# A rebuilt attention prelude ahead of two matmul layers: own landing buffers, four sets of PSUM banks, softmax in PSUM

## The diff under test

Only stages of the prelude and the first slots of the loop change. The 8 k, 8 v and 4 q loads of the prelude and the first three `w_out` chunks get landing buffers of their own (`early`, in places that weights fill later), and the loads are issued in a written order. Each of the four prelude tiles has its own pair of banks, the fourth being that of `h_ps`. VectorE subtracts the maxima in place in PSUM, ScalarE takes the exponentials there, and VectorE's normalisation writes P to SBUF. VectorE pools 6 heads of k instead of 4, TensorE 2 instead of 4. GpSimd pools 6 heads of v and TensorE 2; before it was GpSimd 6 and VectorE 2. ScalarE copies both halves of transposed P for tiles 0 to 2. `x_lo` is written in a stage of its own, `rest_of_x`, placed after the last normalisation. Batch 1's k has a semaphore per head, and its pooling moves partly ahead of the loop. There are 58 dummy matmuls where there were 100.

```diff
@@ -80,11 +80,13 @@
         q_wait = put("q_wait", WI + (FC - 1) * 2048, [P, NT])
 
         y_flat = y_buf[:, :, :].rearrange("p m n -> p (m n)")
-        pT = [pT0[:, :, :], y_buf[:, 0:2, :], act_buf[:, :, :]]
+        first_pT, first_prob = put("first_pT", G, [P, 2, NT]), put("first_prob", G + 4096, [P, H, SP])
+        pT = [pT0[:, :, :], y_buf[:, 0:2, :], act_buf[:, :, :], first_pT[:, :, :]]
         pair_pT = y_flat.rearrange("p (h n) -> p h n", h=H)
         prob = [prob0[:, :, :],
                 y_flat[:, 2 * NT:2 * NT + H * SP].rearrange("p (h s) -> p h s", h=H),
-                kT[:, 1, :, :, :].rearrange("p m i s -> p (m i) s")]
+                kT[:, 1, :, :, :].rearrange("p m i s -> p (m i) s"),
+                first_prob[:, :, :]]
 
         k_pool = [prob[0].rearrange("p h s -> p (h s)")[0:SP, 0:H * D]] * 2 + [pT0[0:SP, 1, :]] * (B - 2)
 
@@ -105,15 +107,20 @@
...
-        h_ps = [ctx.enter_context(nc.psum_tensor(f"h_ps{i}", [P, NT], f32))[:, :] for i in range(2)]
+        h_banks = ctx.enter_context(nc.psum_tensor("h_banks", [P, 2, NT], f32))
         y_banks = ctx.enter_context(nc.psum_tensor("y_banks", [P, 4, NT], f32))
         a_banks = ctx.enter_context(nc.psum_tensor("a_banks", [P, 2, NT], f32))
+        h_ps = [h_banks[:, i, :] for i in range(2)]
         y_ps = [y_banks[:, i, :] for i in range(4)]
-        a_ps = [a_banks[:, :, :], y_banks[:, 0:2, :], y_banks[:, 2:4, :]]
-
-
-        loaded = [sem(f"loaded{i}") for i in range(RING + KC)]
-        waiting = {"k": sem("waiting_k"), "v": sem("waiting_v"), "q": sem("waiting_q")}
+        a_ps = [a_banks[:, :, :], y_banks[:, 0:2, :], y_banks[:, 2:4, :], h_banks[:, :, :]]
+
+
+        late_chunks = ([(WI + 32768, FC // 2 + i) for i in range(H)] + [(WI, FC // 2 - 1 + i) for i in range(H)]
+                       + [(WO + 32768, 4 + i) for i in range(TPB)] + [(WO, 4 + i) for i in range(3)])
+        early = [put(f"early{i}", at + chunk * 2048, [P, NT])[:, :] for i, (at, chunk) in enumerate(late_chunks)]
+        loaded = [sem(f"loaded{i}") for i in range(RING + len(early))]
+        waiting_k = [sem(f"waiting_k{h}") for h in range(H)]
+        waiting = {"v": sem("waiting_v"), "q": sem("waiting_q")}
...
-        s_vp = {e: sem(f"s_vp_{e}") for e in ("gpsimd", "vector")}
+        s_vq, s_v_copied = sem("s_vq"), sem("s_v_copied")
+        s_vp = sem("s_vp")
...
-            return t % len(a_ps) if t < TPB else 0
+            return (3, 1, 2, 0)[t] if t < TPB else 0
...
-        for h in range(1, H):
-            at(h - 1, "pool_k", 1, h)
-        for h in range(2, H):
-            at(h + 2, "pool_v", 1, h)
+        for h, slot in enumerate((1, 3, 4, 5, 6, 6), 2):
+            at(slot, "pool_k", 1, h)
+        at(2, "split_w_in", 0, 4)
+        at(2, "split_w_out", 0, 1)
+        at(3, "clear_kT")
+        at(4, "split_w_out", 0, 2)
+        at(5, "split_w_in", 0, 5)
+        for h in range(H):
+            at(h + 4, "pool_v", 1, h)
         for t in range(TPB, TILES):
...
-        then("warm", 26)
-        for h in range(HH):
+        then("warm", 44)
+        for h in range(H):
             then("pool_k", 0, h)
+        then("transpose_k", 0)
         then("transpose_q", 0)
-        for h in range(HH, H):
-            then("pool_k", 0, h)
-        then("pool_v", 0, 0)
-        then("warm", 8)
-        then("transpose_k", 0)
+        then("scores", 0)
+        for h in range(3):
+            then("pool_v", 0, h)
         then("transpose_q", 1)
-        then("warm", 2)
-        then("scores", 0)
-        then("pool_v", 0, 1)
-        then("pool_v", 0, 2)
         then("exponentials", 0)
         then("scores", 1)
-        then("pool_v", 0, 3)
         then("transpose_q", 2)
         then("exponentials", 1)
-        for h in range(4, H):
+        then("scores", 2)
+        then("transpose_q", 3)
+        for h in range(6, H):
             then("pool_v", 0, h)
-        then("scores", 2)
         then("normalise", 0)
         then("exponentials", 2)
-        then("warm", 8)
         then("transpose_p", 0)
+        then("scores", 3)
+        then("normalise", 1)
+        for h in range(3, 6):
+            then("pool_v", 0, h)
+        then("transpose_p", 1)
+        then("exponentials", 3)
+        then("attend", 0)
         then("split_w_in", 0, 0)
-        then("normalise", 1)
-        then("warm", 14)
-        then("attend", 0)
-        then("transpose_p", 1)
-        then("split_w_in", 0, 1)
-        then("transpose_q", 3)
-        then("split_w_in", 0, 2)
         then("normalise", 2)
         then("attend", 1)
-        then("scores", 3)
+        then("transpose_p", 2)
+        then("normalise", 3)
+        then("split_w_in", 0, 1)
+        then("rest_of_x", 0)
+        then("transpose_p", 3)
+        then("attend", 2)
+        then("rest_of_x", 1)
+        then("warm", 4)
+        then("attend", 3)
+        then("rest_of_x", 2)
+        then("rest_of_x", 3)
+        then("split_w_in", 0, 2)
+        then("split_w_out", 0, 0)
+        for h in range(2):
+            then("pool_k", 1, h)
         then("split_w_in", 0, 3)
-        then("exponentials", 3)
-        then("transpose_p", 2)
-        then("warm", 20)
-        then("normalise", 3)
-        then("attend", 2)
-        then("split_w_in", 0, 4)
-        then("warm", 4)
-        then("transpose_p", 3)
-        then("split_w_out", 0, 0)
-        then("warm", 8)
-        then("split_w_out", 0, 1)
-        then("split_w_in", 0, 5)
-        then("attend", 3)
-        then("split_w_out", 0, 2)
-        then("pool_k", 1, 0)
-        for h in range(2):
-            then("pool_v", 1, h)
-        then("clear_kT")
         then("warm", 10)
...
-        K_BY_TENSOR = {(0, h) for h in range(HH, H)}
-        V_BY_VECTOR = {(0, 1), (0, 2)}
-        tenant = [None] * (RING + KC)
-        landed = [0] * (RING + KC)
+        K_BY_TENSOR = {(0, h) for h in range(H - 2, H)}
+        V_BY_TENSOR = 2
...
-                settle(stage, args, k_pooled(b, h), spare=h if b < 2 and h < KC else None)
+                settle(stage, args, k_pooled(b, h), spare=None if b else h)
...
-                    settle(stage, args, (s_vp[by], v_count[by]))
+                    settle(stage, args, (s_vp, v_pooled(b, h)), spare=None if args[0] else H + args[1])
...
-                settle(stage, args, (s_qT_ps, args[0] + 1), transfers=len(tile_halves(args[0])))
+                settle(stage, args, (s_qT_ps, args[0] + 1), transfers=len(tile_halves(args[0])), spare=2 * H + args[0])
...
-                settle(stage, args, (s_wo_lo, layer * FC + f + 1), spare=f % 2 - RING if layer else None)
+                settle(stage, args, (s_wo_lo, layer * FC + f + 1), spare=f % 2 - RING if layer else 2 * H + TPB + f if f < 3 else None)
...
-        staged_from = max(starts[FIRST] for FIRST in [("split_w_out", (0, 2)), ("split_w_in", (0, 5))])
-        starts.update((load, staged_from + 0.5) for load in WAITED)
-        sync_order = sorted(order, key=lambda item: starts[item])
+        first_loads = [("pool_k", (0, h)) for h in range(H)] + [("transpose_q", (0,)), ("pool_v", (0, 0))]
+        first_loads += [("transpose_q", (1,)), ("pool_v", (0, 1)), ("transpose_q", (2,)), ("pool_v", (0, 2)), ("transpose_q", (3,))]
+        first_loads += [("pool_v", (0, h)) for h in (6, 7, 3, 4, 5)] + [("split_w_in", (0, f)) for f in range(3)]
+        first_loads += [("pool_k", (1, h)) for h in range(H)] + [("split_w_in", (0, 3)), ("split_w_out", (0, 0))]
+        first_loads += [("split_w_out", (0, 1)), ("split_w_in", (0, 4)), ("transpose_q", (TPB,))]
+        first_loads += [("pool_v", (1, h)) for h in range(H)] + [("split_w_in", (0, 5)), ("split_w_out", (0, 2))]
+        sync_order = first_loads + sorted((item for item in order if item not in first_loads), key=lambda item: starts[item])
...
             def transpose_k(b):
                 bank = a_ps[0][:, 1, :]
-                e.wait_ge(*k_pooled(b, H - 1 if b else HH - 1))
+                e.wait_ge(*k_pooled(b, H - 1 if b else H - 3))
                 if b > 0:
-                    e.wait_ge(s_pT[1], k_after(b))
+                    e.wait_ge(*second_half(k_after(b)))
                     if b > 1 and k_after(b) % 2 == 0:
                         e.wait_ge(s_x_lo, k_after(b))
-                for m in range(PAIRS if b else PAIRS // 2):
+                for m in range(PAIRS if b else PAIRS - 1):
                     i = e.transpose(bank[:, m * SP:(m + 1) * SP], k_pool[b][:, m * P:(m + 1) * P], ident[0:SP, 0:SP])
                 i.then_inc(s_kT_ps, 1)
 
@@ -624,6 +632,16 @@
                 for j in range(POOL):
                     i = e.matmul(sums, raw[0:SP, j * D:(j + 1) * D], ident[0:SP, 0:SP], start=j == 0, stop=j == POOL - 1)
                 i.then_inc(s_kq, 1)
+
+            def pool_v(b, h):
+                if b or h < H - V_BY_TENSOR:
+                    return
+                raw, col = v_raw(b, h), HH * SP + (h - H + V_BY_TENSOR) * D
+                e.wait_ge(*v_landed(b, h))
```

(125 more changed lines are left out.)

16 lines of the change are left out of this document (3 added, 13 removed).

## The program it belongs to

```python
def _attn_ref(q, k, v):                     # q, k, v: (8, 8, 576, 64)
    pool = 8
    k_p = k.reshape(B, H, S // pool, pool, D).mean(axis=3)
    v_p = v.reshape(B, H, S // pool, pool, D).mean(axis=3)
    scores = np.matmul(q, k_p.transpose(0, 1, 3, 2)) / np.sqrt(D)
    attn = np.exp(scores - np.max(scores, axis=-1, keepdims=True))
    attn = attn / (np.sum(attn, axis=-1, keepdims=True) + 1e-09)
    return np.matmul(attn, v_p)

    # its x: attn_out, heads side by side, as (4608, 512)
def _moe_ref(x, w_in, w_out):               # 512 -> 2048 -> 512
    h = x @ w_in
    return (h - np.tanh(h)) @ w_out

def _moe2_ref(x, w_in, w_out):              # 512 -> 2048 -> 512
    h = x @ w_in
    g = np.where(h >= 1, h, np.where(h <= -1, 0.0, (h + 1) ** 2 / 4))
    return g @ w_out
```

## Where the time went without the edit

| what | before |
|---|---|
| times of three runs, us | 1687.66, 1683.78, 1684.44 |
| profiled execution: its own time / its span, us | 1683.51 / 1681.7 |
| TensorE matmul busy, share of the span | 1668.5 us, 99% |
| VectorE / ScalarE / GpSimd busy | 872.0 / 664.1 / 246.0 us |
| TensorE busy in 0 to 10, 10 to 20, 20 to 30 us (dummy matmuls on the identity included) | 8.45, 7.99, 8.78 us |
| TensorE busy in 40 to 50, 50 to 60, 60 to 70, 70 to 80 us | 7.30, 9.93, 8.77, 10.00 us |
| VectorE busy in 0 to 10, 10 to 20, 20 to 30, 30 to 40 us | 6.40, 7.03, 8.54, 7.07 us |
| DMA share and rate in 0 to 10, 10 to 20, 20 to 30, 30 to 40, 40 to 50 us | 0.68 at 178 GB/s, 0.80 at 210, 0.50 at 141, 0.85 at 227, 0.91 at 218 |
| GpSimd ends the last pooling of v's heads in the prelude / TensorE starts the first product of P and v | 23.00 / 23.25 us |
| granted TensorE clock in each of those stretches | 1.00 |

### One profiled run, no edit

How to read it: one execution, slowest core, us unless ns; L and a number is a source line. 1 busy time by engine, 2 the same in 40 slices (tenths; PEclk the granted TensorE clock), 3 DMA queues, 4 the chain that set the end, 5 groups by cost and what they waited for, 6 DMA issues and landing times.

```text
span 1681.7 us, 22876 instructions
## 1 busy us (share of the span) xinstructions
PE 1668.5 (99%) x8438; PEld 1428.0 (85%) x8438; DVE 872.0 (52%) x1416; ACT 664.1 (39%) x1231; POOL 246.0 (15%) x373
## 2 busy tenths in 40 slices
PE   8999999999999999999999999999999999999999
PEld 7788888888888888888888898888989888989888
DVE  6766455464463554644353566545446446446443
ACT  4433222222222222222244656445545545545544
POOL 4513002012020020300033652000000000000000
PEclk9999999999999999999999999999999999999999
DMA  7432112022120121210122644544644544644541
GB/s 192 107 80 85 27 49 58 8 58 50 39 62 10 47 58 38 63 34 13 63 63 81 238 151 150 188 121 119 188 125 119 189 119 119 194 114 122 156 116 63
DMA packets 166767, 163.02 MB, mean 97 GB/s; under 512 B 86080, under 2 KB 102464, under 8 KB 166656
## 3 DMA queue, kind: packets, MB, share of 16 engines
q1 hardware_dynamic: 161136, 143.46, 30.4%
q0 software_dynamic: 5520, 18.09, 2.9%
HBM read 127.93 MB, written 33.55 MB: 96 GB/s over the span
## 4 chain that ended last, share of the span: by engine, by line
PE 96%; DVE 1%; DMA 1%; POOL 1%; SPq 1%; ACT 0%; issue 0%; ACTq 0%
PE y_banks L722 8%; PE y_banks L724 8%; PE y_banks L723 8%; PE h_ps L703 8%; PE h_ps L704 8%; PE h_ps L708 8%; PE h_ps L757 7%; PE h_ps L756 7%; PE h_ps L759 7%; PE y_banks L784 5%; PE y_banks L786 5%; PE y_banks L782 5%; PE a_banks L782 3%; PE a_banks L784 3%; PE a_banks L786 3%; PE a_banks L649 2%
## 5 line engine op out<-in xcount | busy, mean ns | idle before, releaser
L930 DVE TENSOR_TENSOR act_buf<-h_ps,act_buf 128x512 f32<-128x512 f32 x144 | 99.5, 691 | 353.8 <-ACT act_buf L1157 353.8
L1157 ACT ACTIVATE act_buf<-h_ps 128x512 f32<-128x512 f32 x144 | 86.1, 598 | 462.1 <-PE h_ps L708 459.4
L703 PE MATMUL h_ps<-x_hi,wi_hi 128*128 128x512 f32 x576 | 228.4, 397 | 2.6 <-DVE act_buf L930 2.6
L722 PE MATMUL y_banks<-g_hi,wo_hi 128*128 128x512 f32 x576 | 229.4, 398 | 0.1
L756 PE MATMUL h_ps<-c_hi,w_ring 128*128 128x384 f32 x672 | 225.9, 336 | 1.1 <-DVE h L1008 1.1
L757 PE MATMUL h_ps<-c_hi,w_ring 128*128 128x384 f32 x672 | 225.8, 336 | 0.0
L704 PE MATMUL h_ps<-x_hi,wi_lo 128*128 128x512 f32 x576 | 224.8, 390 | 0.0
L724 PE MATMUL y_banks<-g_hi,wo_lo 128*128 128x512 f32 x576 | 224.8, 390 | 0.0
L723 PE MATMUL y_banks<-g_lo,wo_hi 128*128 128x512 f32 x576 | 224.7, 390 | 0.0
L759 PE MATMUL h_ps<-c_lo,w_ring 128*128 128x384 f32 x672 | 171.0, 335 | 0.0
L1014 DVE SCALAR_TENSOR_TENSOR r<-h,r 128x384 f32<-128x384 f32 x144 | 87.1, 605 | 133.2 <-ACT r L1224 133.2
(11 more groups left out here) (155 smaller groups left out, 2666.5 us busy)
## 6 DMA issues: line engine op xcount, KB each, us to landing
w_ring<-w_sums SPq DMA_DIRECT2D x280, 256.0 KB, 2.7
w_sums<-w_ring SPq DMA_DIRECT2D x56, 256.0 KB, 2.1
x_raw<-x_scratch SPq DMA_DIRECT2D x6, 1536.0 KB, 8.1
ring<-in_moe_w_out SPq DMA_DIRECT2D x32, 256.0 KB
x_scratch<-y_buf POOLq DMA_DIRECT2D x32, 256.0 KB, 2.8
ring<-in_v SPq DMA_DIRECT2D x56, 144.0 KB
ring<-in_q SPq DMA_DIRECT2D x496, 16.0 KB
ring<-in_k SPq DMA_DIRECT2D x52, 144.0 KB
```

Source lines behind the costliest of these rows:

```text
L703: e.matmul(bank, wi_hi[:, f, c, :], x_hi[:, n % 2, c, :], start=c == 0, stop=False)
L722: e.matmul(y_ps[m], wo_hi[:, f, part], hi, start=first, stop=False)
```

## Measured

New time over old: 0.9961, so close to no change.

The changed kernel took 1678.27 us, the median of four runs (1676.06 to 1678.81), beside 1684.11 us for the kernel before (1683.22 to 1687.66): a ratio of 0.9961, 95% interval [0.9948, 0.9974], so 5.8 us faster. The profiled execution took 1678.53 us with a span of 1676.7 us, 5.0 us under the span before. The prediction was 1676 us, 1671.5 to 1681.5.

The account below looks back on a forecast made before the run. TensorE was taken as full from the loop's first real matmul, apart from two early waits. 1684.4 us less 5.5 from the start and 2.6 from a wait gave 1676 us, 8 times in 10 between 1671.5 and 1681.5.

Parts of the forecast that it names:

- the start: Time up to the loop's first real matmul, at 37.26 us before: forecast at about 31.8 us, 5.5 us earlier.
- VectorE's softmax of the first four tiles: In the prelude: 3.7 us a tile, 14.8 us for four, if VectorE never waits for banks or pooled v.
- the last normalisation: End of VectorE's softmax in the prelude: forecast at 27.5 to 28.5 us.
- The first maxima: Tile 0 in the prelude, at 14.79 us before: earlier k loads should bring them to 12 to 13.5 us.
- the tail from tile 3's transposes to the first real matmul: End of the prelude: transposes, copy, product and rounding forecast to take 3.9 us, as before.
- The 2.6 us wait at the loop's start: TensorE's wait through VectorE, held by batch 1's k loads: earlier loads and per-head semaphores to remove it, 2.6 us.
- The 1.2 us wait of tile 4: TensorE's second wait near the start: may stay, since tile 4's slot is the same; no gain counted.
- The other side: Late v and weights, falling clock: start gains nothing, new waits cost 3 us, 1687 us; within 0.3% 0.14, slower 0.06.

## Looking back

### Why the prediction was right, and which of its terms were off

**What sets the time.** The prediction took TensorE to be full with real work from the first matmul of the loop to the end, apart from a few waits, so that only the start and the waits behind it can move. That is right, but for the clock, which moved too. Following the same row of each step of the loop in both traces gives the lead of the changed kernel: 4.3 us at step 0, 7.6 at step 3, 3.6 at step 4, 5.0 at step 6 and at the end. 1676 us was forecast within 1671.5 to 1681.5; the change took 1678.3 us, where the kernel before took 1684.1.

**The sum.** Forecast were 5.5 us from the start and 2.6 from a wait, 8.1 in all. The traces give 4.3 and 3.2, then 1.4 from a second wait that was not counted, and a loss of 4.0 that was not foreseen: 4.9, which is the 5.0 between the two spans but for rounding (the medians are 5.8 apart). That the total came within 2.3 us of the forecast is in part luck, since the gains that were not counted, 2.0 us, made up for half of the loss. Even without them it would have been near 1680.3 us, inside the range.

**The main cause of the gain.** The start of real matmuls came 4.3 us earlier because VectorE's softmax of the first four tiles took 15.0 us (13.30 to 28.30) instead of 18.5 (14.79 to 33.27) and began 1.5 us earlier. The forecast gave it 14.8 us and the end of the last normalisation 27.5 to 28.5 us (its own terms add up to 26.8 to 28.3); that end came at 28.3. Its reason was that VectorE had waited for the pooling of v and for shared banks. But of those 18.5 us VectorE was busy for 16.6; it was idle for 1.9 us before and for 1.4 after. What made the stretch shorter is above all work taken out of it, 2.9 us: three copies of P, which the forecast didn't name, and two rests of x, which it did. The fourth set of banks is needed for this to pay. With tile 3 put back on tile 0's banks, the first rest of x back in front of it, and the other parts of the change kept, VectorE stood 3.0 us for tile 3's scores and the last normalisation ended 6.6 us later. The granted clock then fell to 0.50 for some 6 us behind a wait of TensorE of 4.4 us, and the kernel took 1691.0 us in the median. No run has four sets of banks and the old work of VectorE, so the two are not priced apart.

**The start, 5.5 us forecast, 4.3 measured.** The first maxima came at 13.30 us, where forecast (12 to 13.5). That was so although VectorE had more to do ahead of them, 6.30 us busy in the first 10 us against 4.48; the 6.40 in the table for the kernel before is the busy time of TensorE's weight loads. What was mis-sized is the tail from tile 3's transposes to the first real matmul: 4.6 us against 3.9 before. In TensorE's order now stand the product of tile 2, 1.09 us, and 4 dummies, 0.6 us, ahead of tile 3's product, which starts at 30.92, though P's last half was copied by 30.15 us.

**The 2.6 us wait at the loop's start.** TensorE waited there for VectorE, which stood at the loads of batch 1's k. The wait went, as forecast, and the lead grew by 3.2 us between steps 0 and 3; what the 0.6 us beyond the wait are no run shows. The reason given was earlier loads and a semaphore per head. With batch 1's k loads behind those of v the kernel took 1677.8 us, as good as unchanged. With the first pooling made to wait for all eight heads as well, it took 1681.6 us, and a 2.9 us wait came back. So the semaphores per head suffice without the early loads; whether the early loads suffice without them was not run. What counts is that VectorE doesn't stand at the last head.

**The term that was missing: "I count 2.6 us" as if no other wait took its place.** The forecast summed the waits that the trace before showed. But those waits had also given VectorE time. With TensorE 7.6 us ahead at step 3, it asked for batch 1's pooled k before VectorE, busy for 9.93 of the 10 us from 40 to 50, could have it. That made a new wait of 2.4 us, and behind it the granted clock fell to 0.50, which cost 1.7 us: 4.0 us of lead gone from step 3 to step 4. The cause is VectorE's queue ahead of the last head. With the heads pooled from half of their values the wait still was 1.8 us, since VectorE then stood 1.8 us at the rest of a w_out chunk whose load landed late. With that split also moved behind the transposes there was no such wait, the clock stayed full, and the kernel took 1674.9 us, 0.6 us of it from an earlier first step. With 18 dummies in the place of the wait the clock stayed full too, and steps 3 to 6 took 21.7 us instead of 23.6. The run at 1674.9 us leaves out half of batch 1's pooling, so it shows the cause and is no better kernel. Without its earlier first step it is at 1675.5 us, so the forecast's 1676 us was about what the change gives when nothing new waits; there too a start forecast 1.2 us too large is made up for by about 2 us that were not counted.

**The 1.2 us wait of tile 4**, the first tile whose attention runs inside the loop, was thought likely to stay. It went, and the lead grew by 1.4 us there; no run shows why.

**The other side.** The forecast's way to no gain was late weights and v, and a falling clock. Late loads didn't hold up the start: the DMA engines moved 231, 236 and 242 GB/s in the second to fourth 10 us, against 210, 141 and 227 before. One w_out chunk did come late in the loop, at 40.84 us with the change and at 43.24 us in the run with half of k's values. The falling clock did happen, at a place not named.

### What to carry to other kernels

When an early wait is removed from the engine that sets the time, ask at once what the other engines did in that time: add up the helper's queue up to the next hand-over, and compare it with the new moment at which it is asked for. Follow one event that recurs in every step through both traces; the lead, step by step, shows in which stretch a gain came and where it went back. When a helper's stretch gets shorter, compare its busy time before and after, to tell waiting that went from work that left. And price a short idle time of TensorE with what the clock may take behind it: here 2.4 us of waiting cost about 4.

### What the runs showed of the hardware that was not expected

A wait of 2.4 us of TensorE was followed by some 3 us at half clock in the change. Half clock, for 3 us or longer, also followed waits of 1.8 us in the run with half of k's values, of 2.1 us in the run with its loads behind v's, of 2.2 and 4.4 us with three sets of banks, of 2.9 us with k awaited together, and of 1.7 us ahead of tile 3's P in the run with 18 dummies. A wait of 2.6 us in the kernel before and one of 1.4 us in the change were followed by none. The rows show the fall, not a rule for it.

Of the four runs of the change, the one with a mean clock of 1.000 took 1676.06 us, the three with 0.999 took 1678.0 to 1678.8. That is 1.9 to 2.8 us more, near the 1.7 us that the clock cost in the one that has a trace. The same prelude fell to half clock at 29 us in the trace of one kernel and not in that of another, with 4.6 us between them in the first real matmul. So a single run of such a kernel can mislead by several us.
